# Scores of a pooled attention: one matmul per head on half of the rows, in place of one per pair of heads with a block diagonal k

**Profile.** One profiled execution on the slowest core, in us unless ns is written; L12 is line 12 of the kernel. 1 busy time (PEld: TensorE's weight loads), 2 busy tenths in 40 slices (PEclk: granted clock), 3 DMA queues, 4 the chain that ended last, 5 costly groups with the idle time before them and its releaser, 6 DMA issues.

```text
span 1728.0 us, 20475 instructions
## 1 busy us (share of the span) xinstructions
PE 1701.4 (98%) x8088; PEld 1401.1 (81%) x8088; DVE 795.6 (46%) x1212; ACT 483.6 (28%) x843; POOL 188.6 (11%) x292
## 2 busy tenths in 40 slices
PE   7999999999999999999999999999999999999999
PEld 6787887888878878788888888888888888888887
DVE  8555445455364454634444343434343443434333
ACT  3342222222222222222244222222222222222222
POOL 5412102012030020300022000000000000000000
PEclk9999999999999999999999999999999999999999
DMA  5432122021121111211043000000000010100000
GB/s 163 115 84 73 27 56 48 7 62 43 33 66 37 33 42 37 68 31 43 23 118 116 25 29 21 25 25 19 30 19 31 16 34 13 37 6 25 1 25 25
DMA packets 120192, 74.76 MB, mean 43 GB/s; under 512 B 80928, under 2 KB 97312, under 8 KB 120096
## 3 DMA queue, kind: packets, MB, share of 16 engines
q1 hardware_dynamic: 114656, 55.62, 12.9%
q0 software_dynamic: 5440, 17.83, 2.7%
HBM read 54.53 MB, written 18.87 MB: 42 GB/s over the span
## 4 chain that ended last, share of the span: by engine, by line
PE 93%; DVE 4%; DMA 1%; ACT 0%; issue 0%; SPq 0%; POOL 0%; DVEq 0%
PE h_ps L490 15%; PE h_ps L491 15%; PE h_ps L495 15%; PE y_banks L514 8%; PE y_banks L516 8%; PE y_banks L515 8%; PE y_banks L510 7%; PE y_banks L511 7%; PE y_banks L512 7%; DVE prob L540 3%; PE a_banks L436 2%; PE a_banks L474 2%; PE a_banks L445 1%; DMA ring<-in_k 1%; DMA ring<-in_q 1%
## 5 line engine op out<-in xcount | busy, mean ns | idle before, releaser
L490 PE MATMUL h_ps<-x_hi,wi_hi 128*128 128x512 f32 x1152 | 453.3, 393 | 0.0
L491 PE MATMUL h_ps<-x_hi,wi_lo 128*128 128x512 f32 x1152 | 449.3, 390 | 0.0
L638 DVE SCALAR_TENSOR_TENSOR act_buf<-act_buf 128x512 f32<-128x512 f32 x144 | 99.6, 692 | 459.5 <-ACT act_buf L756 459.5
L495 PE MATMUL h_ps<-x_lo,wi_hi 128*128 128x512 f32 x1152 | 308.1, 389 | 0.0
L636 DVE TENSOR_TENSOR act_buf<-h_ps,act_buf 128x512 f32<-128x512 f32 x144 | 99.4, 690 | 361.3 <-ACT act_buf L754 361.3
L756 ACT ACTIVATE act_buf<-h_ps,half 128x512 f32<-128x512 f32 x144 | 99.4, 690 | 574.7 <-PE h_ps L495 574.7
L490 PEld LDWEIGHTS h_ps<-x_hi,wi_hi 128*128 128x128 f32 x1152 | 216.8, 188 | 45.2 <-issue 1.1
L495 PEld LDWEIGHTS h_ps<-x_lo,wi_hi 128*128 128x128 f32 x1152 | 216.3, 188 | 45.4
L491 PEld LDWEIGHTS h_ps<-x_hi,wi_lo 128*128 128x128 f32 x1152 | 216.8, 188 | 44.2
L510 PE MATMUL y_banks<-g_hi,wo_hi 128*128 128x512 f32 x576 | 229.9, 399 | 0.0
L511 PE MATMUL y_banks<-g_lo,wo_hi 128*128 128x512 f32 x576 | 225.0, 391 | 0.0
(11 more groups left out here) (96 smaller groups left out, 1253.6 us busy)
## 6 DMA issues: line engine op xcount, KB each, us to landing
x_scratch<-y_buf POOLq DMA_DIRECT2D x36, 256.0 KB, 2.9
ring<-x_scratch SPq DMA_DIRECT2D x36, 256.0 KB
ring<-in_v SPq DMA_DIRECT2D x60, 144.0 KB
ring<-in_moe_w_in SPq DMA_DIRECT2D x32, 256.0 KB
ring<-in_moe_w_out SPq DMA_DIRECT2D x32, 256.0 KB
out_y<-y_buf POOLq DMA_DIRECT2D x32, 256.0 KB, 2.6
ring<-in_k SPq DMA_DIRECT2D x56, 144.0 KB
ring<-in_q SPq DMA_DIRECT2D x496, 16.0 KB
```

The lines of the kernel that those rows point to most:

```text
L490: e.matmul(bank, wi_hi[:, f, c, :], x_hi[:, n % 2, c, :], start=c == 0, stop=False)
L491: e.matmul(bank, wi_lo[:, f, c, :], x_hi[:, n % 2, c, :], start=False, stop=False)
L495: i = e.matmul(bank, wi_hi[:, f, c, :], x_lo[:, n % 2, c, :], start=False, stop=c == KC - 1)
L638: e.scalar_tensor_tensor(buf, buf, 1.0, buf, ALU.min, ALU.mult).then_inc(s_q2, 1)
```

**Timings so far.**

| what | value |
|---|---|
| median of 3 runs | 1732.11 us (1728.32 to 1732.16) |
| the profiled execution | 1729.8 us, span 1728.0 us |
| TensorE matmuls | 1701.4 us busy, 98% |
| VectorE, ScalarE, GpSimd | 46%, 28%, 11% |
| granted TensorE clock, mean | 0.997 |

**Reference program.**

```python
# q, k, v: (8, 8, 576, 64) f32; POOL = 8, so 72 pooled keys per head
k_p = k.reshape(B, H, 72, 8, D).mean(axis=3)
v_p = v.reshape(B, H, 72, 8, D).mean(axis=3)
scores = (q @ k_p.transpose(0, 1, 3, 2)) / np.sqrt(D)
scores -= scores.max(axis=-1, keepdims=True)
attn = np.exp(scores)
attn /= attn.sum(axis=-1, keepdims=True) + 1e-9
x = (attn @ v_p).transpose(0, 2, 1, 3).reshape(4608, 512)
h = x @ moe_w_in                      # 512 -> 2048
x = (h - np.tanh(h)) @ moe_w_out      # 2048 -> 512
h = x @ moe2_w_in
g = where(h >= 1, h, where(h <= -1, 0, (h + 1)**2 / 4))
return g @ moe2_w_out
```

**Modification.** k is stored without zeros, 128 rows and 72 columns for each pair; the even head's rows are 0 to 63, the odd head's 64 to 127. Each head has a matmul of its own over 64 rows and 72 columns; even heads go to one PSUM bank, odd ones to the other, and so the order of heads in the probabilities becomes even ones first. One ScalarE copy places k where two did, the zeroing of the block diagonal is gone, and the third buffer of probabilities, which lay in k's second buffer, has its own memory.

```diff
--- before.py
+++ after.py
@@ -51,7 +51,8 @@
         y_buf = sb("y_buf", [P, 4, NT])
         ring = sb("ring", [P, RING, NT])
         v_pool = sb("v_pool", [SP, 2, H * D])
-        kT = sb("kT", [P, 2, PAIRS, 2, SP])
+        kT = sb("kT", [P, 2, PAIRS, SP])
+        prob2 = sb("prob2", [P, H, SP])
         y_flat = y_buf[:, :, :].rearrange("p m n -> p (m n)")
 
 
@@ -62,7 +63,7 @@
 
         prob = [sb("prob", [P, H, SP])[:, :, :],
                 y_flat[:, 2 * NT:2 * NT + H * SP].rearrange("p (h s) -> p h s", h=H),
-                kT[:, 1, :, :, :].rearrange("p m i s -> p (m i) s")]
+                prob2[:, :, :]]
 
         k_pool = prob[0].rearrange("p h s -> p (h s)")[0:SP, 0:H * D]
         row_max, row_sum = (sb(n, [P, 2, H]) for n in ("row_max", "row_sum"))
@@ -98,7 +99,6 @@
         s_pT_ps, s_pT = sem("s_pT_ps"), [sem("s_pT0"), sem("s_pT1")]
         s_pv = sem("s_pv")
         s_prob = sem("s_prob")
-        s_kT_zero = sem("s_kT_zero")
         s_x_hi, s_x_lo = sem("s_x_hi"), sem("s_x_lo")
         s_h = sem("s_h")
         s_t = sem("s_t")
@@ -244,7 +244,6 @@
         then("split_w_out", 0, 2)
         for h in range(2):
             then("pool_v", 1, h)
-        then("clear_kT")
         then("warm", 10)
         then("narrow_ring")
         for slot in range(2 * (STEPS + LAG)):
@@ -429,12 +428,13 @@
                     e.wait_ge(s_pT[1], t)
                 elif before(t):
                     e.wait_ge(s_x_lo, before(t))
-                e.wait_ge(s_kT, 2 * (tile_halves(t)[-1][0] + 1))
+                e.wait_ge(s_kT, tile_halves(t)[-1][0] + 1)
                 for m in range(PAIRS):
-                    at = (m % 2) * 2 * SP
                     for b, row, _, n in tile_halves(t):
-                        i = e.matmul(banks[row:row + n, m // 2, at:at + 2 * SP], qT[:, 0, m * P + row:m * P + row + n],
-                                     kT[:, b % 2, m, :, :], start=True, stop=True)
+                        for par in range(2):
+                            rows = slice(par * D, (par + 1) * D)
+                            i = e.matmul(banks[row:row + n, par, m * SP:(m + 1) * SP], qT[rows, 0, m * P + row:m * P + row + n],
+                                         kT[rows, b % 2, m, :], start=True, stop=True)
                 i.then_inc(s_sc, 1)
 
             def transpose_p(t):
@@ -455,9 +455,9 @@
                 for h in range(H):
                     m, par = divmod(h, 2)
                     for b, row, _, n in tile_halves(t):
-                        at = (h % HH) * P + row
+                        at = m * P + row
                         i = e.matmul(bank[par * D:(par + 1) * D, m * P + row:m * P + row + n],
-                                     v_pool[:, b % 2, h * D:(h + 1) * D], src[0:SP, h // HH, at:at + n],
+                                     v_pool[:, b % 2, h * D:(h + 1) * D], src[0:SP, par, at:at + n],
                                      start=True, stop=True)
                 i.then_inc(s_pv, 1)
 
@@ -472,7 +472,7 @@
                         for par in range(2):
                             at, h = (m % 2) * 2 * P + row, 2 * m + par
                             i = e.matmul(a_banks[par * D:(par + 1) * D, m // 2, at:at + n],
-                                         v_pool[:, b % 2, h * D:(h + 1) * D], pair_pT[0:SP, h, row:row + n],
+                                         v_pool[:, b % 2, h * D:(h + 1) * D], pair_pT[0:SP, par * HH + m, row:row + n],
                                          start=True, stop=True)
                     if m % 2:
                         i.then_inc(s_pv, 1)
@@ -548,10 +548,6 @@
                 e.reduce_sum(v_pool[:, b % 2, h * D:(h + 1) * D], buf[0:SP, :].rearrange("p (j d) -> p d j", j=POOL),
                              AX.X).then_inc(s_vp["vector"], 1)
 
-            def clear_kT():
-                e.wait_ge(s_pT_ps, 2 * len(a_ps))
-                e.memset(kT[:, 1, :, :, :], 0.0).then_inc(s_kT_zero, 1)
-
             def shuffle_q(t):
                 e.wait_ge(loaded[Q_BUF], q_landed[t])
                 e.wait_ge(s_sc, t)
@@ -656,12 +652,11 @@
                         e.wait_ge(s_pv, TPB * (n + 2))
                     e.tensor_copy(y_buf[:, m, :], y_ps[m]).then_inc(s_y_out[m], 1)
 
-            part = {"pool_k": pool_k, "pool_v": pool_v, "clear_kT": clear_kT, "shuffle_q": shuffle_q,
+            part = {"pool_k": pool_k, "pool_v": pool_v, "shuffle_q": shuffle_q,
                     "exponentials": exponentials, "normalise": normalise, "transpose_p": transpose_p, "attend": attend,
                     "attend_pair": attend_pair, "split_w_out": split_w_out, "split_x2": split_x2, "form_h": form_h,
                     "split_g": split_g, "add_y": add_y}
             e.memset(half[:, 0:1], 0.5).then_inc(s_half, 1)
-            e.memset(kT[:, 0, :, :, :], 0.0).then_inc(s_kT_zero, 1)
             for stage, args in order:
                 if stage in part:
                     part[stage](*args)
@@ -674,12 +669,8 @@
                 e.wait_ge(s_kT_ps, b + 1)
                 if b >= 2:
                     e.wait_ge(s_sc, first_tile(b - 1) + 1)
-                else:
-                    e.wait_ge(s_kT_zero, b + 1)
-                for par in range(2):
-                    rows = slice(par * D, (par + 1) * D)
-                    e.activation(kT[rows, b % 2, :, par, :], bank[rows, 0:PAIRS * SP].rearrange("p (m s) -> p m s", m=PAIRS),
-                                 ACT.Copy).then_inc(s_kT, 1)
+                e.activation(kT[:, b % 2, :, :], bank[:, 0:PAIRS * SP].rearrange("p (m s) -> p m s", m=PAIRS),
+                             ACT.Copy).then_inc(s_kT, 1)
 
             def transpose_q(t):
                 e.wait_ge(s_qT_ps, t + 1)
```

**Predicted.** TensorE was taken to bound the kernel; a score batch would go from 0.98 us to 0.72 plus 0.1 us, 0.16 us less per tile, 36 times, or 6 us: 1726 us, range 1715 to 1740.

**Effect.** Run time stayed within half a per cent, up by 0.28%.

| what | before | after |
|---|---|---|
| median of 12 runs each | 1729.43 us (1727.22 to 1733.29) | 1734.75 us (1732.69 to 1736.04) |
| ratio, 95% interval | | 1.0028 [1.0019, 1.0037] |
| the profiled execution | 1729.8 us, span 1728.0 us | 1734.33 us, span 1732.5 us |

The account below looks back on a forecast made before the run.

Parts of the forecast that it names:

- TensorE holds the path, and each score batch lengthens it by its own time: Whole kernel: TensorE busy 98% of the span; each score batch adds its first start to the next group's start.
- A batch costs 0.98 us before the change: Score batch before: 8 records in 1.14 us, about 122 ns apart, so 0.98 us; 36 batches some 35 us.
- Row halves overlap as column halves do: Changed score matmuls: row halves overlap like column halves, whose 128-column records start 54 ns apart; without overlap, still 0.98 us.
- A record costs about 45 ns, a batch 0.72 us: Changed score batch of 16 records: about 45 ns each, 0.72 us, before the shape change is added.
- its upper end: Changed score records: if 128 weight columns need twice what 64 take, at most 54 ns each, a batch 0.86 us.
- a fully hidden load: Changed score records: if weight loads hide, 31 ns each, a batch 0.49 us.
- Changing the shape costs perhaps 0.1 us: Score batch after the change: changing the shape adds perhaps 0.1 us to the 0.72 us.
- The floor of the rival, 81 ns for each record, from the four transposes of k: Score records no faster than 81 ns: a batch 1.3 us, the kernel 1747 us; strongest way to slower (slower: 0.18).

**Why the prediction was wrong.**

The change made the kernel 5.3 us slower (1734.75 against 1729.43 us, ratio 1.0028 [1.0019, 1.0037]); the forecast was 6 us faster, with a range that held the time. The main cause: for a full tile's scores TensorE now leaves the 128 x 128 shape of the array and goes back to it, which costs 0.33 us a tile, and the overlap of the two row halves gives back only 0.08 us, since loads of 128 weight columns, and not streams, set its pace. (A record below is one of the two entries that a float32 matmul has in the trace, each with a weight load of its own.)

- **TensorE holds the path, and each score batch lengthens it by its own time.** Right. A full tile's place between two feed-forward matmuls grew from 1.11 to 1.36 us, that of a tile that spans two batch entries fell from 1.45 to 0.98 us; for the 28 full and 4 spanning tiles among the feed-forward work 28 x 0.25 - 4 x 0.47 = 5.1 us, nearly all of the 5.3 us.

- **A batch costs 0.98 us before the change.** Right as a pace, eight records at 122 ns. From its first start to the next group's it was 0.88 us, and its place between the feed-forward matmuls 1.11 us.

- **Row halves overlap as column halves do.** Right: records come in twos, taken as one of each half, that start 7 ns apart, and with all even heads first, so that the halves work together less, the kernel took 1749.79 us.

- **A record costs about 45 ns, a batch 0.72 us.** Too small, and this is the first term that failed. Two records, one of each half, take 112 ns, 56 ns for each, so the eight twos of a batch take 0.90 us. The prediction had nearly that case as its upper end (54 ns for each record, if 128 weight columns load in twice the time of 64) and put its centre between it and a fully hidden load. The 112 ns belong to the loads: in a kernel that leaves out half of the score columns, so that half as much is streamed, the distance stayed 112 ns, with twice as many it became 122 ns, the time of that stream, and with all even heads first one half by itself kept 108 to 112 ns. In the kernel before, with half of its columns streamed, a load of all 128 rows had the same 110 to 112 ns. There the stream of 144 columns, 122 ns, had just covered it; one of 72 columns, 61 ns, doesn't. With every tile in two parts of 64 tokens, so 64 weight columns in place of 128, the kernel took 1724.56 us, 0.9978 [0.9969, 0.9988] of the kernel before.

- **Changing the shape costs perhaps 0.1 us.** The larger miss, and a term put down without a row behind it. A full tile grew by 0.25 us although the pace took away 0.98 - 0.90 = 0.08 us, so 0.33 us came from the ends. The batch's first record starts 0.32 us after the last one ahead of it (0.23 before). Its weight load starts with it, where before it ran ahead by 0.23 us (at 99.17 for a record at 99.40), so the next two records follow after 0.17 us and not 0.11. The matmul behind starts 0.20 us after the last record (0.03 before). The kernel before, put into another shape by 64-token parts with the streams left as long as they were, pays 0.34 us a tile and took 1741.58 us, 1.0066 [1.0049, 1.0083]. The number of records is not what is paid for: the 0.32 us ahead of the batch were the same with 16 and with 32. The price could be read in the kernel before: its spanning tiles had such a shape already, and took 1.45 us where full ones took 1.11, and its product with v, on 64 weight columns too, starts 0.32 us behind the feed-forward record ahead of it (130.25 to 130.57 us).

- **The floor of the rival, 81 ns for each record, from the four transposes of k.** It was not what happened: two records came in 112 ns, 56 ns for each. The transposes' loads of 128 columns start (0.33 - 0.14) / 3 = 63 ns apart, faster than those of the score matmuls, so a transpose was the wrong row to price a matmul's load by; why it loads faster no run here shows. And 81 ns is a mean of three unequal steps: in the kernel before the second record starts 119 ns after the first, the others 62 and 63 ns apart.

Together: 0.72 + 0.1 us for the batch was expected, 0.90 + 0.33 measured, against 0.98 before, which turns -0.16 us a tile into +0.25 us; the four spanning tiles, which the prediction had not set apart, gave 1.9 us back. That the measured time lies inside the range is no sign that the sum was right.

The Trainium skill bears on both terms. Its page "TensorEngine Tiling (Array Packing)", Key Properties, says that a change of the tiling mode drains the engine; the 0.33 us of this trace agree, though the page gives no figure. Its page "TensorE: Matmul & The Clock Gate", LDWEIGHTS, says that a load's time goes by its columns, not its rows, at columns / 1.2 in ns; an estimate by it is 107 ns for 128 columns, and the trace agrees with 112 ns for 64 rows and for 128, but not for the transposes' loads at 63 ns.

**What to carry to other kernels.**

Before a matmul is split so that halves of the array work side by side, price the weight load by its columns, from a batch whose stream is shorter than the load, and not from one whose stream hides it: the split halves the stream but not the load. A short batch in another shape between matmuls of the full array pays the way in and out every time (0.33 us here, a third of the batch), so it has to save more than that; look for a batch in that shape that the kernel already has, as the tiles that span two batch entries were here. Where a shape change has to be paid anyway, quarters of 64 rows and 64 columns cut load and stream alike, and here only they won.

**What the runs showed of the hardware.**

- Successive records of the float32 score matmuls with 128 weight columns on the same rows came 110 to 112 ns apart once the first load was done, whether 36 or 72 columns streamed and whether 64 or 128 rows were used; with 64 weight columns on quarters of the array 32 records took 0.66 us to the next matmul, and their distance was 63 ns for four, about the 61 ns of the stream.
- The first record of a score batch in the shapes 64 x 128, 128 x 64 and 64 x 64 started 0.32 us after the feed-forward record ahead of it, with its weight load; in the shape 128 x 128 it started 0.23 us after it, and its load had been started 0.23 us before.
- Weight loads into the unused row half run ahead while the other half still works: with all even heads first the load taken as the odd half's first started 0.51 us into the batch, ahead of the sixth even one at 0.55 us, and the batch took 1.55 us where eight and eight in a row would take 1.8.
